# Attention and two MLPs: from natural layout and two phases to a transposed layout with the phases interleaved

## The chip, the cores and the metric

The kernel runs on one core of a Trainium2 chip. The core has a matrix engine, TensorE (PE in the profile, its weight loads are PEld), a vector engine VectorE (DVE), a scalar engine ScalarE (ACT), GpSimd (POOL) and SyncE (SP), which here only starts transfers. Each engine works through its own queue in order and waits for the others on semaphores. Operands lie in SBUF (128 partitions); matmuls write to PSUM (8 banks of 2 KB in each partition). The metric is the device time of one execution in microseconds (us), the median of three runs: 1796.31 us before (1793.86 to 1797.29).

## The reference

Attention over 4 batches of 12 heads, 448 tokens, head size 64; then two residual MLPs of width 768 with 3072 hidden features, the second behind a low-rank mixing over the tokens. All is fp32.

```python
q_n, k_n = rmsnorm(q, g_q), rmsnorm(k, g_k)
scores = q_n @ k_n.T / sqrt(64);  attn = softmax(scores);  out = attn @ v   # for each of 48 heads
x = out with heads side by side                                           # (4, 448, 768)
xn = (x - mean) / sqrt(var + 1e-6) * g_ln
x = x + relu(xn @ w_ch1) @ w_ch2                                          # first MLP
u = x + (x.T @ U @ V).T                                                   # rank 32, over the tokens
out = u + relu(u @ w_ch1') @ w_ch2'                                       # second MLP
```

## The kernel before

**Products in three parts.** [...] ACT makes the high part by a copy to fp32r, DVE the low part by subtracting it. Scores, both MLPs and the mixing work in this way. The last product of attention (exponentials times v, L322) is plain fp32.

**Two blocks.** `attention` runs first, for all 48 heads, then `mlps`. Between them all engines meet. The 448 tokens are cut into 4 groups of 112 (token = 4p + i), and x (`x_all`) is kept with tokens on partitions ("natural").

**Attention.** A step of its software pipeline works on several heads: squares of q and k on POOL (L249), their sums on DVE (L486), the root by a power on POOL (L267), k scaled (L271) and transposed on PE (L333), split by ACT (L389) and DVE (L469). q comes transposed from memory and is split in the same way (L396, L476), high and low part stacked to 128 rows, so that a tile of scores takes two products of 448 columns, against `k_hi` and `k_lo` (L296, L297), four tiles a head. DVE takes the maximum of each row (L444), ACT the exponential with the sum of the row (L372). PE transposes the exponentials, 16 pieces a head in four groups (L308), ACT and DVE copy them out (L382, L463), PE multiplies them with v (L322), and DVE scales by the inverse of the sum into `x_all` (L505). The loops are hardware loops over pairs of heads.

**MLPs.** Eight stages, one for each batch and MLP, each over 24 blocks of 128 hidden features. `hidden` (L733) makes a block (18 products), ACT and DVE split it (L817, L932), and `output` (L750) adds its contribution to six PSUM banks `y_ps`, which hold the output of the whole stage (18 products). Two banks `h_ps` carry everything else. Weights come by two transfers of 384 KB for each block (L98, L99) and are split by ACT (L781, L782) and DVE (L844, L845). Input and output of a stage change the layout: x is transposed in before the stage (L669; L658 for the first), the finished `y_ps` banks are copied out and transposed back in the next stage (L680), and DVE adds them to x (L891). The mixing of tokens lies beside blocks 9 to 21 of a stage (L698, L706). Layer norm uses DVE's statistics instructions on natural rows.

PE's order in a stage is written out: hidden block j + 1, then what is beside block j, then output of block j.

Of the kernel before, what the change touches and what calls it, by code (L numbers as in the profile page):

```python
# [12 lines left out]
ds = bass.ds  # L21


def mixer_kernel(nc, q, q_t, k, v, g_q, g_k, g_ln, w1a, w2a, u_lr, v_lr, w1b, w2b, out):
    B, H, S, D = q.shape
    DM = H * D
    FF = w1a.shape[1]
    R = u_lr.shape[1]
    NI = 4
    TP = S // NI  # L30
    J = B * H
    DC = DM // P
    FC = FF // P
    HALF = DM // 2
    HH = H // 2
    NW = 4
    AHEAD = NW - 1
    RD = P // R
    assert TP * NI == S and DC * P == DM and FC % NW == 0 and D * 2 == P


    q_h = q.rearrange("b h (p i) d -> (b h) p i d", i=NI)
    k_h = k.rearrange("b h (p i) d -> (b h) p i d", i=NI)
    qt_h = q_t.rearrange("b h d s -> (b h) d s")
    v_h = v.rearrange("b h (p i) d -> (b h) p i d", i=NI)
    out_t = out.rearrange("b (p i) d -> b p i d", i=NI)

    with ExitStack() as ctx:
# [3 lines left out]
        def ps(name, shape, c=ctx):  # L52
            return c.enter_context(nc.psum_tensor(name, shape, F32))
# [4 lines left out]
        x_all = sb("x_all", [TP, J, NI, D])  # L58
        ident = sb("ident", [P, P])

        w1_raw = sb("w1_raw", [P, NW, DC, P])
        w2_raw = sb("w2_raw", [P, NW, DM])
        w1_hi, w1_lo = sb("w1_hi", [P, NW, DC, P], F32R), sb("w1_lo", [P, NW, DC, P], F32R)
        w2_hi, w2_lo = sb("w2_hi", [P, NW, DM], F32R), sb("w2_lo", [P, NW, DM], F32R)
        in_nat = sb("in_nat", [TP, NI, DM])
        stats = sb("stats", [TP, NI, 2, 6])
        moments = sb("moments", [TP, NI, 2])
        var_eps = sb("var_eps", [TP, NI])  # L70
        rstd = sb("rstd", [TP, NI])
        g_col = sb("g_col", [P, DC])
        u_sb = sb("u_sb", [TP, NI, RD, R])
        v_raw = sb("v_raw", [P, S])
        v_st = sb("v_st", [P, S], F32R)
        w_in = [sem(f"w_in{r}") for r in range(NW)]
        small_in, vhi_ok, v_ok = sem("small_in"), sem("vhi_ok"), sem("v_ok")
        w_free = sem("w_free")
        w_hi_done = sem("w_hi_done")
        w_lo_done = sem("w_lo_done")  # L80
# [24 lines left out]
def attention(nc, ctx, sb, ps, sem, env):  # L105
# [12 lines left out]
    with ExitStack() as own:  # L118
# [45 lines left out]
        def head(pair, n):  # L164
            return 2 * pair + n
# [825 lines left out]
```

## Time and profile before

| | us |
|---|---|
| median of 3 runs | 1796.31 |
| lowest, highest | 1793.86, 1797.29 |
| span of the profiled execution | 1794.6 |
| PE busy | 1766.4 (98%) |
| DVE busy | 913.4 (51%) |
| ACT busy | 706.3 (39%) |
| POOL busy | 202.1 (11%) |

The time of the profiled execution itself is not listed apart from its span; the runs' median lies 1.7 us above the span. An engine is busy while one of its instructions runs; instructions of one engine can overlap, so that durations in a row are longer than the distance from start to start. The distance is what a sum over many instructions needs. The chain of waits that ends last lies on PE for most of the MLPs.

### The profile page before, as it was taken

Reading aid. Unit: us, or ns where it says so; the run is one execution under the profiler, and the core shown is the slowest. Engines: PE = TensorE matmul, PEld = TensorE weight load, DVE = VectorE, ACT = ScalarE, POOL = GpSimd, SP = SyncE. Lnnn points to the kernel's source line nnn. Section 1 sums busy time; section 2 is a strip of 40 time slices with the busy share of each in tenths; the row PEclk is TensorE's granted clock in tenths of the full one; section 3 lists DMA queues with packets and bytes.
Section 4 is the critical chain, followed back from the end, with each engine's and each line's share of the span. In section 5 each row is a group of like instructions: output and inputs, shape, how many; then the busy total and the mean of one; then the engine's idle time right before and its main releaser. Section 6 shows DMA issues by size and latency. Waiting matters only on the chain.

```text
span 1794.6 us, 29017 instructions
## 1 busy us (share of the span) xinstructions
PE 1766.4 (98%) x10272; PEld 1655.9 (92%) x10272; DVE 913.4 (51%) x1595; ACT 706.3 (39%) x1268; POOL 202.1 (11%) x201
## 2 busy tenths in 40 slices
PE   6999999999999999999999999999999999999998
PEld 5999999899999999999999999999999999999997
DVE  7999999743344444444444444444433433343332
ACT  5777777522333323332333233323222322232221
POOL 6666666000000000000000000000000000000000
PEclk9999999999999999999999999999999999999999
DMA  2222224233333233333333333332433333333320
GB/s 73 69 69 72 68 71 139 87 106 116 113 106 103 93 111 101 106 106 106 105 108 100 102 100 106 106 106 89 138 121 106 97 131 121 106 99 128 121 88 31
DMA packets 205744, 180.41 MB, mean 101 GB/s; under 512 B 12497, under 2 KB 179281, under 8 KB 205649
## 3 DMA queue, kind: packets, MB, share of 16 engines
q1 hardware_dynamic: 203280, 173.51, 30.3%
q10 hardware_dynamic: 2368, 5.51, 0.8%
q8 instruction: 75, 1.23, 0.3%
q14 instruction: 21, 0.16, 0.0%
HBM read 173.48 MB, written 5.51 MB: 100 GB/s over the span
## 4 chain that ended last, share of the span: by engine, by line
PE 80%; DVE 0%; issue 0%; ACT 0%
PE h_ps L733 39%; PE y_ps L750 38%; PE h_ps L680 1%; PE h_ps L669 1%; PE h_ps L698 1%; PE h_ps L706 0%; PE y_ps L658 0%; DVE in_nat L891 0%; ACT in_hi L786 0%; DVE in_lo L854 0%; DVE in_lo L851 0%; DVE y_t L927 0%
## 5 line engine op out<-in xcount | busy, mean ns | idle before, releaser
L844 DVE TENSOR_TENSOR w_lo<-w_raw,w_hi 128x768 fp32r<-128x768 f32 x190 | 182.0, 958 | 674.0 <-ACT w_hi L782 674.0
L750 PE MATMUL y_ps<-h_hi,w_hi 128*128 128x448 f32 x1152 | 424.4, 368 | 0.0
L733 PE MATMUL h_ps<-in_hi,w_hi 128*128 128x448 f32 x1152 | 415.9, 361 | 3.1 <-DVE in_lo L851 1.1
L733 PE MATMUL h_ps<-in_hi,w_lo 128*128 128x448 f32 x1152 | 417.9, 363 | 0.0
L750 PE MATMUL y_ps<-h_hi,w_lo 128*128 128x448 f32 x1152 | 417.8, 363 | 0.0
L750 PE MATMUL y_ps<-h_lo,w_hi 128*128 128x448 f32 x1152 | 417.7, 363 | 0.0
L733 PE MATMUL h_ps<-in_lo,w_hi 128*128 128x448 f32 x1152 | 417.4, 362 | 0.0
L781 ACT ACTIVATE w_hi<-w_raw 128x768 fp32r<-128x768 f32 x189 | 159.7, 845 | 538.1 <-PE y_ps L750 538.1
L817 ACT ACTIVATE h_hi<-h_ps 128x448 fp32r<-128x448 f32 x192 | 104.7, 545 | 380.1 <-PE h_ps L733 338.5
L733 PEld LDWEIGHTS h_ps<-in_hi,w_hi 128*128 128x128 f32 x1152 | 215.6, 187 | 19.1 <-DVE in_lo L851 1.5
L733 PEld LDWEIGHTS h_ps<-in_lo,w_hi 128*128 128x128 f32 x1152 | 216.2, 188 | 15.8
L750 PEld LDWEIGHTS y_ps<-h_lo,w_hi 128*128 128x128 f32 x1152 | 216.7, 188 | 14.0
L750 PEld LDWEIGHTS y_ps<-h_hi,w_hi 128*128 128x128 f32 x1152 | 215.9, 187 | 13.5
L750 PEld LDWEIGHTS y_ps<-h_hi,w_lo 128*128 128x128 f32 x1152 | 216.1, 188 | 13.0
L733 PEld LDWEIGHTS h_ps<-in_hi,w_lo 128*128 128x128 f32 x1152 | 216.1, 188 | 12.4
L845 DVE TENSOR_TENSOR w_lo<-w_raw,w_hi 128x768 fp32r<-128x768 f32 x190 | 180.7, 951 | 0.0
L322 PEld LDWEIGHTS av_ps<-v_nat,e_t 112*112 112x112 f32 x1536 | 172.7, 178 | 5.2
L322 PE MATMUL av_ps<-v_nat,e_t 112*112 112x64 f32 x1536 | 174.2, 257 | 0.0
L782 ACT ACTIVATE w_hi<-w_raw 128x768 fp32r<-128x768 f32 x189 | 156.4, 827 | 0.0
L932 DVE SCALAR_TENSOR_TENSOR h_lo<-h_ps,h_hi 128x448 fp32r<-128x448 f32 x192 | 118.9, 619 | 71.6 <-ACT h_hi L817 70.9
L372 ACT ACTIVATE e_nat<-scores,nbias,rs_all 112x448 f32<-112x448 f32 x192 | 138.0, 721 | 40.3 <-DVE nbias L452 40.2
L444 DVE TENSOR_REDUCE nmax<-scores 112x1 f32<-112x448 f32 x192 | 113.2, 615 | 4.3 <-PE scores L297 1.6
(90 smaller groups left out, 1407.3 us busy)
## 6 DMA issues: line engine op xcount, KB each, us to landing
w_raw<-in_moe_w_ch SPq DMA_DIRECT2D x384, 384.0 KB, 3.8
qk_raw<-in_q SPq DMA_DIRECT2D x48, 112.0 KB, 2.0
qk_raw<-in_k SPq DMA_DIRECT2D x48, 112.0 KB, 2.1
qt_raw<-in_q_t SPq DMA_DIRECT2D x48, 112.0 KB, 2.5
v_nat<-in_v SPq DMA_DIRECT2D x48, 112.0 KB, 2.0
out<-o_nat ACTq DMA_DIRECT2D x12, 336.0 KB, 5.0
out<-in_nat ACTq DMA_DIRECT2D x4, 336.0 KB, 3.1
u_sb<-in_moe_U SPq DMA_DIRECT2D x4, 56.0 KB, 2.5
```

Of the source, the lines that this page charges most:

```text
L322: last = nc.tensor.matmul(av_ps[:TP, m * D:(m + 1) * D], e_t[:, m, c, :], v_nat[:, slot, c, :], start=(c == 0), stop=(c == NI - 1))
L372: nc.scalar.activation(e_nat[:, i, :], scores[i][:TP, :S], ACT.Exp, bias=nbias[:, i:i + 1], scale=rs_all[:, ds(g, 1), i:i + 1].rearrange(" ...
L444: nc.vector.reduce_max(nmax[:, i:i + 1], scores[i][:TP, :S], axis=AX, negate=True).then_inc(rawmax_done, 1)
L669: last = nc.tensor.transpose(h_ps[c % 2][:, i * TP:(i + 1) * TP], in_nat[:, i, c * P:(c + 1) * P], ident[:TP, :TP])
L733: last = nc.tensor.matmul(h_ps[j % 2][:, :S], w[:, j % NW, c, :], x[:, c, :], start=(c == 0 and t == 0), stop=(c == DC - 1 and t == 2))
L750: last = nc.tensor.matmul(y_ps[c][:, :S], w[:, j % NW, c * P:(c + 1) * P], x[:, j % 2, :], start=(j == 0 and t == 0), stop=(j == FC - 1 an ...
L781: nc.scalar.activation(w1_hi[:, r], w1_raw[:, r], ACT.Copy)
L782: nc.scalar.activation(w2_hi[:, r], w2_raw[:, r], ACT.Copy).then_inc(w_hi_done, 1)
L817: nc.scalar.activation(h_hi[:, j % 2, :], h_ps[j % 2][:, :S], ACT.Relu).then_inc(hhi_done, 1)
L844: nc.vector.tensor_tensor(w1_lo[:, r], w1_raw[:, r], w1_hi[:, r].bitcast(F32), ALU.subtract)
L845: nc.vector.tensor_tensor(w2_lo[:, r], w2_raw[:, r], w2_hi[:, r].bitcast(F32), ALU.subtract).then_inc(w_lo_done, 1)
L932: nc.vector.scalar_tensor_tensor(h_lo[:, j % 2, :], h_ps[j % 2][:, :S], 0.0, h_hi[:, j % 2, :].bitcast(F32), ALU.max, ALU.subtract).then_i ...
```

## The change

The kernel is written anew. Its parts:

- **Layout.** x is kept transposed (features on partitions, tokens along the row) from the attention to the output, which is stored transposed. The host lays q, k, v, the weights and the output out differently (`laid_out`): q, k and v of two heads come in one transfer, and a weight block in one transfer of 384 KB with rows of 3 KB.
- **Attention in pairs of heads.** Two heads share the 128 rows of `q_hi`, `q_lo`, `k_hi`, `k_lo`. A tile of scores is six products, three for each head, each over 64 rows. Exponentials are normalised on POOL before they are transposed. Transposed exponentials are split in high and low part (`et_hi`, `et_lo`), v too, its parts side by side as 128 columns; a product gives the head's result in one half of the partitions and the correction by v's low part in the other, which ACT copies across and DVE adds.
- **Units.** A stage is 48 units of 18 products: 4 groups of 6 hidden blocks and then 6 output blocks, each over these 6. An output unit's bank is added to x by DVE. Three banks rotate.
- **Order.** One walk for all engines: 72 steps of attention (8 steps a pair), then a step ahead of each unit until the 206 steps are done. MLP stages of batch 0 run beside the attention of later batches. No hardware loops are left.
- **Layer norm** by products with a matrix of 1/768 and with a column of it, squares on ACT and sums on POOL.
- **`WHOLE = 0`** means that no pair uses plain fp32 exponentials.

```diff
-        attention(nc, ctx, sb, ps, sem, locals())
-        mlps(nc, ctx, sb, ps, sem, locals())
...
+    PER = 8
+    TURN_LAG = VALUE_LAG = 2
+    WHOLE = 0
+    STEPS = PER * (NP_ + 1) + TURN_LAG + VALUE_LAG + 2
+    ALONE = PER * (PB + 3)
+    NR = 3
+    NB = 3
+    NE = 3
...
+        m_ps = ps("m_ps", [P, NB, 512])
+        s_ps = ps("s_ps", [P, 2, 512])
+        et_ps = [ps(f"et_ps{i}", [P, 512]) for i in range(2)]
+        av_ps = ps("av_ps", [P, 512])
...
+        def score_of(n):
+            t, i = divmod(n, PER)
+            return (t, i // 2) if 0 <= t < NP_ and i % 2 == 0 else None
+        def turn_of(n):
+            t, i = divmod(n - PER - TURN_LAG, PER)
+            return (t, i // NI, i % NI) if 0 <= t < NP_ else None
...
+        SQUARES, ROOT, Q_SPLIT, K_NORM, TURN_K = 1, 2, 3, 3, 6
+        LN_MEAN, LN_SQUARE, LN_VAR, LN_RSTD, LN_IN = 37, 38, 42, 43, 44
...
+        def walk(start, step, unit):
+            start()
+            for k in range(-ALONE, K):
+                if k + ALONE < STEPS:
+                    step(k + ALONE)
+                unit(k)
...
+                def normalise(t, i):                                   # POOL
+                    pool.wait_ge(rinv_done, NI * t + i + 1)
+                    for h in range(2):
+                        e = e_nat[:, t % 2, h, i, :]
+                        nc.gpsimd.tensor_scalar(e, e, rinv[:, t % 2, h, i:i + 1], 1.0, ALU.mult,
+                                                ALU.mult).then_inc(nrm_done, 1)
...
+                def score(t, i):                                       # PE
...
+                    wait(pe, exp_done, 2 * (m - 1 if score_alone(t, i) else m))
+                    to = score_bank(t, i)
+                    for a, b in ((q_hi, k_hi), (q_hi, k_lo), (q_lo, k_hi)):
+                        for h in range(2):
+                            rows = slice(h * D, (h + 1) * D)
+                            last = nc.tensor.matmul(to[:, h], a[rows, t % 2, i * TP:(i + 1) * TP], b[rows],
+                                                    start=a is q_hi and b is k_hi, stop=a is q_lo)
...
+                def turn_e(t, h, c):                                   # PE
+                    if c == 0:
+                        pe.wait_ge(nrm_done, PER * t + PER - 1 + h)
+                    to = bank("e", t, h, c)
+                    for i in range(NI):
+                        last = nc.tensor.transpose(to[:TP, i * TP:(i + 1) * TP], e_nat[:, t % 2, h, i, c * TP:(c + 1) * TP],
+                                                   ident[:TP, :TP])
...
+                def value(t, h, c):                                    # PE
...
+                    for e in (et_hi, et_lo):
+                        last = nc.tensor.matmul(value_bank(t, h), v_st[:, t % 2, h, c, :], e[:, j % NE, :],
+                                                start=c == 0 and e is et_hi, stop=c == NI - 1 and e is et_lo)
...
+                def step(n):                                           # PE
+                    if (at := turn_of(n)):
+                        turn_e(*at)
+                    if (at := score_of(n)):
+                        score(*at)
+                    if (at := prep_of(n)) and at[1] == TURN_K:
+                        turn_k(at[0])
+                    if (at := value_of(n)):
+                        value(*at)
...
+                def step(n):                                           # ACT
+                    if (at := turn_of(n)):
+                        e_high(*at)
+                    if (at := score_of(n - 1)):
+                        exponential(*at)
+                    if (at := prep_of(n)):
+                        if at[1] == Q_SPLIT:
+                            q_high(at[0])
+                        if at[1] == TURN_K:
+                            k_high(at[0])
...
+                def step(n):                                           # DVE
+                    if (at := turn_of(n)) and not whole(at[0]):
+                        e_low(*at)
+                    if (at := score_of(n)):
+                        maximum(*at)
+                    if (at := score_of(n - 3)):
+                        inverse(*at)
...
+                def unit(k):                                           # PE, its products
...
+                    pe.wait_ge(wlo_done, k + 1)
+                    wait(pe, m_free, k - NB + 1)
...
+                    for c in range(DC):
+                        if hidden and r == 0:
+                            pe.wait_ge(inlo_done, DC * s + c + 1)
+                        if not hidden and a == DC and c >= DC - 2:
+                            pe.wait_ge(m_free, k - DC + c + 1)
+                        for n, (a_w, x) in enumerate(((w_hi, x_hi), (w_hi, x_lo), (w_lo, x_hi))):
+                            last = nc.tensor.matmul(to[:, :S], a_w[:, k % NR, c * P:(c + 1) * P], x[:, c, :],
+                                                    start=c == 0 and n == 0, stop=c == DC - 1 and n == 2)
```

## Rows read from the trace of the kernel before

**Rows 1.** The page: busy time of each engine, and PE's granted clock in 40 slices.
```profile
PE 1766.4 (98%) x10272; PEld 1655.9 (92%) x10272; DVE 913.4 (51%) x1595; ACT 706.3 (39%) x1268; POOL 202.1 (11%) x201
...
PEclk9999999999999999999999999999999999999999
```
**Rows 2.** Stretches: start:end us, length, busy us of each engine, PEclk, DMA, GB/s.
```profile
40.00:330.00 290.00, 290.00 (x2637) 277.46 (x2636) 276.23 (x671) 227.12 (x534) 173.06 (x168) 1.00 0.28 79
...
344.50:1784.80 1440.30, 1437.24 (x7348) 1343.71 (x7345) 595.95 (x838) 453.88 (x680) 3.02 (x3) 1.00 0.32 106
1784.80:1794.60 9.80, 3.86 (x25) 2.41 (x24) 4.71 (x9) 0.00 (x0) 0.00 (x0) 1.00 0.44 140
```
**Rows 3.** Timeline of PE and chain of waits in MLPs: start, us, what, count.
```profile
510.06 0.37 PE L733 MATMUL h_ps<-in_hi,w_lo 128*128 128x448 f32 x1
510.27 0.55 PE L669 MATMUL h_ps<-ident,in_nat 112*128 112x112 f32 x4
510.58 0.45 PE L750 MATMUL y_ps<-h_hi,w_hi 128*128 128x448 f32 x1
510.87 0.36 PE L750 MATMUL y_ps<-h_lo,w_hi 128*128 128x448 f32 x1
...
534.84 3.61 PE y_ps L750 x18
```
**Rows 4.** Timeline in the attention: weight loads of two score products.
```profile
318.97 0.18 PEld L296 LDWEIGHTS scores<-k_hi,q_st 128*112 128x112 f32 x1
...
319.07 0.18 PEld L297 LDWEIGHTS scores<-k_lo,q_st 128*112 128x112 f32 x1
```
**Rows 5.** Timeline of DVE and ACT in the attention, at 201 us.
```profile
200.95 0.15 DVE L452 TENSOR_TENSOR nbias<-nmax,rs_all 112x2 f32<-112x2 f32 x1
201.01 0.16 DVE L495 TENSOR_SCALAR edn<-esum 112x4 f32<-112x4 f32 x1
201.40 0.62 DVE L463 COPY e_t<-et_ps 112x448 f32<-112x448 f32 x1
...
201.33 0.72 ACT L372 ACTIVATE e_nat<-scores,nbias,rs_all 112x448 f32<-112x448 f32 x1 [0.42 <-DVE nbias L452]
...
202.05 0.72 ACT L372 ACTIVATE e_nat<-scores,nbias,rs_all 112x448 f32<-112x448 f32 x1
```
**Rows 6.** Groups by line, 100 to 300 us; last from page: count | busy, mean ns.
```profile
L444 DVE TENSOR_REDUCE nmax<-scores 112x1 f32<-112x448 f32 x123 | 72.5, 614 | 1.9
L267 POOL TENSOR_TENSOR rs_all<-qk_ms,m_half 112x8 f32 x23 | 44.9, 1952 | 51.1 <-DVE qk_ms L488 51.1
L271 POOL TENSOR_TENSOR kn<-qk_raw,rs_all 112x256 f32<-112x256 f32 x62 | 36.7, 612 | 5.8 <-POOL rs_all L267 5.3
L382 ACT ACTIVATE e_t<-et_ps 112x448 f32<-112x448 f32 x61 | 33.1, 542 | 21.9 <-PE et_ps L308 20.0
L249 POOL TENSOR_TENSOR qk_sq<-qk_raw 112x512 f32<-112x512 f32 x31 | 32.2, 1040 | 0.0
L486 DVE TENSOR_REDUCE qk_ss<-qk_sq 112x8 f32<-112x512 f32 x30 | 20.3, 675 | 0.0
...
L844 DVE TENSOR_TENSOR w_lo<-w_raw,w_hi 128x768 fp32r<-128x768 f32 x190 | 182.0, 958 | 674.0 <-ACT w_hi L782 674.0
```
**Rows 7.** Timeline of the start: first DVE work, first transposes, two score products.
```profile
3.43 0.69 DVE L425 TENSOR_TENSOR first_sq<-qk_raw 112x512 f32<-112x512 f32 x1 [3.43 <-DMA qk_raw<-in_k]
...
8.55 0.98 PE L333 MATMUL kt_ps<-ident,kn 112*128 112x112 f32 x4 [8.55 <-DVE kn L436]
...
18.28 0.57 PE L297 MATMUL scores<-k_lo,q_st 128*112 128x448 f32 x1
18.65 0.57 PE L296 MATMUL scores<-k_hi,q_st 128*112 128x448 f32 x1
```
**Rows 8.** Transfers: what, queue, count, KB each, median us to landing.
```profile
w_raw<-in_moe_w_ch SPq DMA_DIRECT2D x384, 384.0 KB, 3.8
qk_raw<-in_q SPq DMA_DIRECT2D x48, 112.0 KB, 2.0
```

More of the change, by code:

```diff
@@ L238, in _, with store @@
+                def store(b, c, k):
+                    sp.wait_ge(m_free, UN * (B + b) + UN - DC + c + 1)
+                    sp.dma_start(out_t[b, c], x_t[:, b, c, :]).then_inc(out_done, 16)
+                walk(start, step, unit)
+                store(B - 1, DC - 1, K)
+                sp.wait_ge(out_done, 16 * B * DC)
             @block.gpsimd
@@ L282, in _, with unit @@
+                def unit(k):
+                    b, r = ln_for(k)
+                    if b is not None and LN_SQUARE <= r < LN_SQUARE + DC // 2:
+                        for c in range(2 * (r - LN_SQUARE), 2 * (r - LN_SQUARE) + 2):
+                            add_squares(b, c)
+                    if b is not None and r == LN_VAR:
+                        root_var(b)
+                walk(start, step, unit)
             @block.tensor
@@ new lines, in mean, with variance @@
+                def mean(b):
+                    pe.wait_ge(xsum_done, (PB - 1) * (b + 1))
+                    nc.tensor.matmul(bank("mean", b)[:, :S], mean_w[:], xsum[:], start=True, stop=True).then_inc(te_done, 1)
+                def variance(b):
+                    pe.wait_ge(xsq_done, (DC - 1) * (b + 1))
+                    to = bank("var", b)
+                    for i in range(NI):
+                        last = nc.tensor.matmul(to[:TP, i:i + 1], xsq[:, i * TP:(i + 1) * TP], ones_c[:],
+                                                start=True, stop=True)
+                    last.then_inc(te_done, 1)
@@ L354, in _ @@
+                walk(start, step, unit)
             @block.scalar
             def _(act):
-                for half in range(2):
-                    for c, g in enumerate((g_q, g_k)):
-                        act.dma_start(g2[half * D:(half + 1) * D, c:c + 1],
-                                      g.rearrange("(d o) -> d o", o=1)).then_inc(g_in, 16)
-                act.wait_ge(const_ok, 1)
-                nc.scalar.activation(esum[:1, 0, :1], m_half[:1, :1], ACT.Exp)
-                act.wait_ge(gqk_ok, 2)
@@ L366, in exponential @@
-                def exponential(pair, n, i):
-                    if not real(pair, n):
-                        return
-                    g, slot = head(pair, n), n % 2
-                    act.wait_ge(max_done, 2 * g + i // 2 + 1)
-                    wait(act, te_done, NI * g + i - NI + 1)
-                    nc.scalar.activation(e_nat[:, i, :], scores[i][:TP, :S], ACT.Exp, bias=nbias[:, i:i + 1],
-                                         scale=rs_all[:, ds(g, 1), i:i + 1].rearrange("p a c -> p (a c)"), accum_out=esum[:, slot, i:i + 1]).then_inc(exp_done, 1)
@@ L977 @@
-def kernel(**inputs):
     import concourse.bacc as bacc
```

1385 lines of the change are left out of this document (641 added, 744 removed).

## The prediction

> **What bounds the kernel now.** The page comes first. TensorE (PE) is busy for 98% of the span, at full clock in every slice [rows 1]. The table of stretches shows that this holds in both halves of the program: in the attention, 40 to 330 us, PE is busy without a gap while VectorE (DVE) is busy 95% of it; in the two MLPs, 344.5 to 1784.8 us, PE is busy for 1437.2 of 1440.3 us, DVE for 596 and ScalarE (ACT) for 454 [rows 2]. So only fewer PE microseconds make this kernel faster, and hiding one phase in the other brings nothing by itself: PE is the full engine in both. The timeline of PE gives the prices. A product of 448 columns takes a slot of 0.20 us; 18 of them, what a block of 128 hidden features costs in one direction (a "unit"), take 3.61 [rows 3]. Four fp32 transposes and the product behind them take from 510.27 to 510.87; from the product ahead (510.06) that is 0.81 for two products' slots, so the four cost 0.41, of which 0.09 is the slower first product (0.29 in place of 0.20) [rows 3]. 384 units at 3.60 us are 1382.4 us of the 1440.3; the other 57.9 are the transposes in and out of the natural layout and the token mixing.
>
> **The change, part by part.** The profiled execution has a span of 1794.6 us; the median of the runs is 1796.3, so I add 1.7 to a span.
>
> *The units* stay 384 with 18 products each: 1382.4 us. The accumulation moves to DVE adds (one for each output unit, 0.62 us by the 448-element copy of [rows 5]), beside 3.6 us of PE: nothing. Their banks rotate over three; the product that needs the last hidden block is the 16th of its unit, 3.0 us after the block was done, against 0.54 for the high part and 0.62 for the low part: hidden, with 1.8 to spare.
>
> *Transposes.* x stays transposed from the attention to the output, so the transposes in and back with their y copies go. What remains beside the units: for each of three batches a mean product, four small variance products and four transposes, about 2.0 us (6); for each of four batches the mixing: 8 groups of transposes at 0.41 at most, 16 products of 384 columns at 384/448 of a slot and 6 of a whole one, 7.2 us (29). Together 35 in place of 57.9.
>
> *Attention on PE.* A pair of heads has 32 transposes of exponentials in 8 groups (3.3 us with their switches), 4 for k (0.4), 16 value products of 448 columns (3.2, in place of 64 fp32 products), and 24 score products with 64 rows each. For these the trace has no row. They come as head 0 and head 1 in turn, on the two halves of the rows and into two banks. Upper bound: one slot each, 4.8 us. Lower bound: a slot for two, 2.4 us. The weight loads would allow the lower: two stand 0.10 us apart [rows 4], so two fit in a slot. The two products share neither rows nor bank nor result, so I take 2.4, and keep 4.8. Going from halves back to whole products may cost what a change of kind costs now (0.29 in place of 0.20 [rows 3]); I take 0.09 for each of 60 score groups (5), between nothing and twice that.
> [...]
>
> *What overlaps.* PE, ACT, DVE and GpSimd (POOL) each walk one written-out order: 72 steps of attention alone, then a step ahead of each of units 0 to 133. Beside units fall 15 pairs of scores (15 x 2.4 = 36), 16.25 of turns (16.25 x 3.3 = 54), 15 of k (6) and 16.5 of values (53), with the changes 154 us of PE work. A step and a unit are 4.75 us of PE. DVE has 1.8 of attention (14.7, below, over 8 steps), 0.96 for the low weights [rows 6] and 0.62 for the bank in it, ACT about 2.8 with as many parts, POOL 2.2: all have room. A score waits for the exponentials of the one before, two units back; they end some 2 us earlier. So I count no waits there.
>
> *The 72 steps alone* decide the case, because there PE waits. In steady state a pair has on DVE 8 low parts (0.55 apart), 4 maxima over 896 elements (0.61 for 448, 0.68 for 512 [rows 6], so 1.04), 4 bias products, 4 times 0.39 for the inverse [rows 5], a sum of 1024 (1.16) and five of about 0.6: 14.7 us. But the order makes a longer loop over two steps: low part 0.62, maximum 1.04, bias to the start of the exponential 0.38 (200.95 to 201.33 [rows 5]), two exponentials at 0.72, then ACT's next high part 0.54 [rows 6], for which DVE waits; with 0.1 of hand-over 4.1 us. Four loops are 16.4; ACT's q copy and two corrections lie in the loop as well, 1.6. POOL has 8 normalisations of 448, which by 0.61 for 256 and 1.04 for 512 elements [rows 6] are 0.93 each (7.5; there is no row with one input, half is possible), squares 1.9, a root of 16 at twice the 1.95 for 8 (3.9), k 1.0, the split of v 2.4, the sum of x 0.9, so 17.7 at most, and it waits for DVE once. The first transposes of a pair follow its last normalisation directly: 0.9. That is 18.9 a pair, with 14.7 (DVE alone) and 21 (POOL with its wait) as ends.
> Start: the first transfer now brings 688 KB for a pair; 384 KB take 3.8 us and 112 KB 2.0 [rows 8], so 5.8; it lands at 6.5, where the kernel before began its squares at 3.4 [rows 7]. Squares, sum, root, k, four transposes at half clock (0.98 [rows 7]), k's parts and the first scores at half clock lead to the first maximum at about 19; pair 0's four scores and pair 1's preparation, 12 us on POOL, then its four normalisations, put step 10 at 36. Steps 10 to 71 are 62/8 x 18.9 = 146. In the last 11 of them lies the layer norm of batch 0 with its centring (2.9 on DVE), squares (ACT and POOL in turn), a root that ACT waits for behind a pair's root (up to 7), and six scalings and splits: 16 beyond the slack. So unit 0 starts at 198, where it now starts at 344.5.
>
> *End.* No transposes back; the last add (0.6) and a transfer of 224 KB (about 3): 4.5, against 9.8 now [rows 2].
>
> Sum: 198 + 1382.4 + 154 + 35 + 4.5 = 1773.9; with the 1.7 outside the span the time is 1775.6, forecast as 1775, 1.2% below the 1796.3 of now.
>
> **The rivals.**
> *Score products one after another.* PE then has 2.4 us more in each of 15 pairs beside units, 36: 1811, slower by 0.8%. It decides the sign from 21 of these 36 us up, that is when a group of six takes 0.35 us more than the 0.6 I took. [...] Chance 0.22.
> [...]
> *The 72 steps are slower*: POOL is the bound with 21 us a pair (16 more), or PE, busy for half of these steps, is granted the half clock there as in the first 20 us, where a slot took 0.37 [rows 7]. The forecast's 9.3 us of PE in a pair would become 18, at the edge. About 20 more: 1795, no change. Chance 0.15.
> *The 72 steps are quicker*: the normalisations cost half and the loop is looser than I think; 16 us a pair (22 less) and 9 less for the norm: 1744. Chance 0.18.
> *The forecast*, 1757 to 1793: chance 0.45.
>
> **How the numbers follow.** A measurement of this kernel can tell about 0.2% (3.6 us) from no change, so faster is below 1792.7 and slower above 1799.9. The forecast and the quicker case are faster (0.63); of the slower start a third is faster, a third the same, a third slower; of the scores in turn 0.1 is faster, 0.15 the same, the rest slower. That is 0.69 faster, 0.08 the same, 0.23 slower after rounding, with a part of the slower side for waits between units, which I count at nothing and which cost 13 us at 0.1 us in each of 134 steps. The range that leaves out a tenth on each side goes from 1740 to 1813; the likeliest case's own is 1757 to 1793.
>
> **What would show it.** The changed kernel's first product of a unit at about 198 us; two records of score products, of heads 0 and 1, that start less than 0.1 us apart; a score group of six in 0.6 us, not 1.2; a period near 4.75 us of units with steps up to about the 134th, and 3.60 behind it with no idle PE; in the steps alone, ACT waiting for the bias and DVE for the high parts at PE busy half of the time; POOL's normalisation near 0.93. I am wrong if unit 0 starts before 180 or after 215, if PE idles by more than 1% behind it, or if the score groups take over 0.8 us.

## The result and the profile after

The changed kernel takes 1850.97 us (median of 4 runs, 1845.94 to 1852.02) where the kernel before took 1796.8 on the same chip: ratio 1.0294, 95% interval 1.0277 to 1.0311. The forecast was 1775 with a range of 1740 to 1813; it was wrong in sign and size. The profiled execution has a span of 1849.3, 75.4 above the forecast's 1773.9. (Where the diffs below change a kernel's line count, its line numbers move by a few.)

The page after, the rows that answer to [rows 1]:

```profile
PE 1749.8 (95%) x8976; PEld 1553.0 (84%) x8976; DVE 1052.1 (57%) x1640; ACT 744.6 (40%) x1372; POOL 408.1 (22%) x413
...
PEclk9787899999999999999999999999999999999999
```

Its table of stretches: the steps alone, units 0 to 133 with a step each, the other 250 units, the end (columns as in [rows 2]):

```profile
40.00:207.00 167.00, 118.46 (x585) 80.38 (x585) 119.35 (x240) 98.75 (x224) 113.93 (x127) 0.78 0.15 43
207.40:905.80 698.40, 674.89 (x3632) 592.00 (x3631) 469.94 (x763) 332.05 (x661) 263.06 (x253) 0.99 0.30 94
905.80:1846.10 940.30, 940.30 (x4697) 870.80 (x4695) 444.16 (x602) 299.20 (x453) 8.14 (x6) 1.00 0.34 110
1846.10:1849.30 3.20, 0.15 (x1) 0.00 (x0) 0.62 (x1) 0.00 (x0) 0.00 (x0) 1.00 0.19 72
```

PE's busy time fell by only 16.6 us, and 99.5 us of the span now lie outside it, 48.5 of them in the steps alone from 40 us on and 23.5 in the second stretch. Held against the forecast's terms:

```
                          forecast   after   more
unit 0 starts at            198      207.4    9.4
units 0 to 133, steps       642      698.4   56
250 units and what's left   929      940.3   11.3
end                           4.5      3.2   -1.3
```

The 56 are of three kinds. PE's timeline of a step with scores between two units shows the first:

```profile
301.47 0.36 PE L573 MATMUL m_ps<-in_hi,w_lo 128*128 128x448 f32 x1
301.67 0.55 PE L452 MATMUL et_ps<-ident,e_nat 112*112 112x112 f32 x4
302.15 0.46 PE L443 MATMUL s_ps<-k_hi,q_hi 64*112 64x448 f32 x2
302.44 0.36 PE L443 MATMUL s_ps<-k_lo,q_hi 64*112 64x448 f32 x2
302.64 0.37 PE L443 MATMUL s_ps<-k_hi,q_lo 64*112 64x448 f32 x2
302.94 0.47 PE L472 MATMUL av_ps<-et_hi,v_st 112*128 112x448 f32 x1
303.25 0.36 PE L472 MATMUL av_ps<-et_lo,v_st 112*128 112x448 f32 x1
```

The two halves do run in one slot (each row holds two records). But going into halves costs 0.48 from the transposes to the first score, against 0.31 from four transposes to a whole product in [rows 3]; the group takes 0.79 with a slower first product; and the next whole one again has 0.31 to its successor. From a unit's last product to the next unit's first, PE takes 1.99 us with a score group and 1.01 without: 0.98 for a group, where the forecast had 0.6 + 0.09. Over 60 groups that is 17 us. (By the periods of whole units, 5.49 and 4.46 us, it is 1.03, but these hold some of the longer slots of the third kind.) The forecast had priced the change into halves and out too low.

The second is waiting, about 30 of the 56 (56 less 17 for the groups and 9 for the slot, below). What units take beyond the usual period of their kind adds up to 30 us too, nearly all of it in some 17 units, most of them about 8 units (one pair) apart. Of the waits of 207 to 905 us (who waited for whom: total, times, longest), four rows with larger totals stand above these three; ACT's wait for a weight transfer is the one that the forecast had no place for:

```profile
...
ACT w_hi L587 <- DMA w_raw<-in_w: 80.4, 13, 7.4
DVE h_lo L888 <- ACT h_hi L710: 50.5, 48, 2.4
POOL xsum L371 <- DVE x_t L789: 40.7, 3, 32.7
```

ACT should not wait for weights that have three buffers. The chain of waits around one of the 13 shows why it did, and further down, how the layer norm's root (L385) stands behind a pair's (L333) (start, us, what):

```profile
402.18 1.25 POOL e_nat L359 x2
403.44 0.70 POOL v_st L347 x2
404.14 0.07 issue
404.21 2.26 POOL v_st L351 x2
406.51 0.04 issue
406.54 0.33 SPq L256
406.87 0.05 issue
406.92 0.64 SPq L259
407.56 0.04 issue
407.61 5.94 DMA w_raw<-in_w
...
414.32 0.53 ACT h_hi L710
...
431.19 2.91 POOL rs L333
434.10 0.98 POOL rstd L385
435.10 0.64 ACT sq L635
```

Read it upwards: ACT's work waits for a weight transfer; that was issued at 407.6 because SP issues in order, and ahead of it stood the transfers of a later pair (L256, L259), which waits until POOL has split the pair's v out of the same buffer (L351). Once free, the 896 KB of the pair go out first and the 384 KB of weights land 5.94 us after issue; 3.0 is the page's median.

The third is the slot. Behind the attention, the chain of waits of after shows units of 18 products:

```profile
1504.27 3.64 PE m_ps L573 x18
...
1516.25 3.65 PE m_ps L573 x18
```

3.65 where [rows 3] had 3.61. By the starts in nanoseconds a product follows the last after 202.7 ns on average late in the program, in a pattern that repeats within a unit (203, 202, 203, 199, 207); in the kernel before it is 200.2 (198, 201, 201). PE is busy without a gap in both, at granted clock 1.00. A second pattern (207, 207, 206) fills 37 of units 0 to 133 and 9 of the 250 behind them, so that the mean over units 0 to 133 is 203.9. Over all 384 x 18 products the mean is 203.1 against 200.1: 21 us, 9 of them in the second stretch.

### The profile page after: what moved, and what is told of

Its sections match the earlier page's. It is cut to its first block, busy times and chain, and to the rows that moved or that the text cites. A ratio compares the mean times of both kernels' runs of the same rounds, so it can differ in the third digit from the quotient of the medians.

```text
span 1849.3 us, 23410 instructions
## 1 busy us (share of the span) xinstructions
PE 1749.8 (95%) x8976; PEld 1553.0 (84%) x8976; DVE 1052.1 (57%) x1640; ACT 744.6 (40%) x1372; POOL 408.1 (22%) x413
## 4 chain that ended last, share of the span: by engine, by line
PE 76%; POOL 6%; DVE 6%; DMA 4%; issue 3%; ACT 3%; SPq 1%; ACTq 0%; POOLq 0%; DVEq 0%
PE m_ps L573 67%; DMA w_raw<-in_w 4%; PE av_ps L472 2%; PE et_ps L452 2%; POOL e_nat L359 2%; PE s_ps L443 2%; ACT e_nat L604 2%; POOL v_st L351 1%; POOL rs L333 1%; DVE et_lo L777 1%; POOL v_st L347 1%; DVE nmax L758 1%; DVE x_t L789 1%; PE et_ps L512 1%; PE et_ps L501 1%
## 5 line engine op out<-in xcount | busy, mean ns | idle before, releaser
L573 PE MATMUL m_ps<-in_hi,w_hi 128*128 128x448 f32 x1152 | 425.8, 370 | 0.0
L573 PE MATMUL m_ps<-h_hi,w_hi 128*128 128x448 f32 x1152 | 424.3, 368 | 0.0
L573 PE MATMUL m_ps<-in_lo,w_hi 128*128 128x448 f32 x1152 | 423.9, 368 | 0.0
L573 PE MATMUL m_ps<-in_hi,w_lo 128*128 128x448 f32 x1152 | 423.7, 368 | 0.0
L573 PE MATMUL m_ps<-h_lo,w_hi 128*128 128x448 f32 x1152 | 421.6, 366 | 0.0
L573 PE MATMUL m_ps<-h_hi,w_lo 128*128 128x448 f32 x1152 | 421.6, 366 | 0.0
L573 PEld LDWEIGHTS m_ps<-in_lo,w_hi 128*128 128x128 f32 x1152 | 218.6, 190 | 18.3 <-issue 0.6
L573 PEld LDWEIGHTS m_ps<-in_hi,w_hi 128*128 128x128 f32 x1152 | 218.5, 190 | 18.3 <-issue 0.6
L573 PEld LDWEIGHTS m_ps<-in_hi,w_lo 128*128 128x128 f32 x1152 | 218.3, 189 | 18.1
L573 PEld LDWEIGHTS m_ps<-h_lo,w_hi 128*128 128x128 f32 x1152 | 217.0, 188 | 17.1
L777 DVE TENSOR_TENSOR et_lo<-et_ps,et_hi 112x448 fp32r<-112x448 f32 x192 | 118.5, 617 | 42.2 <-ACT et_hi L616 42.0
```

The costliest lines, as they stand in the source:

```text
L573: last = nc.tensor.matmul(to[:, :S], a_w[:, k % NR, c * P:(c + 1) * P], x[:, c, :], start=c == 0 and n == 0, stop=c == DC - 1 and n == 2)
L777: nc.vector.tensor_tensor(et_lo[:, e % NE], bank_of("e", t, h, c)[:TP, :S], et_hi[:, e % NE].bitcast(F32), ALU.subtract).then_inc(empty_of ...
```

## The experiments

Three theories of the loss were put against rivals: SP's queue; the halves; and the slot, set by where tiles lie in memory. (Each expectation names its own two theories A and B.) For the steps alone, the forecast's loop over two steps was tested. "Unit 0" and "134" below are the starts of these units.

**a1_weights_first.** SP issues the weights of a unit ahead of the pair's transfers.

```diff
-                walk(start, step, unit)
+                start()
+                for k in range(-ALONE, K):
+                    unit(k)
+                    if k + ALONE < STEPS:
+                        step(k + ALONE)
```

> Edit: SyncE's queue takes each unit's weight transfer ahead of the attention step's transfer of a head pair, nothing else. Theory A (the waits between units come from SyncE: it stands at the pair's transfer until POOL has split v, so the next weights are issued late and land behind 900 KB, and ACT, in order, holds everything behind them): about 2 us in each of 13 pairs go, 1851 becomes 1822 to 1830, and ACT's wait for weights falls from 80 us to under 20. Theory B (the waits are a symptom of POOL or ACT being late anyway): within 5 us of 1851, the wait only gets another name.

Measured: 1824.75, ratio 1.0157 (1.014 to 1.0173), 26 less than after. Units 0 to 133 take 670.6 instead of 698.4, and ACT's wait for weight transfers falls from 80.4 us to 3.6 (209 to 880 us). The waits now begin:

```profile
POOL e_nat L363 <- DVE rinv L776: 314.1, 50, 9.2
ACT h_hi L714 <- PE m_ps L577: 155.2, 70, 3.8
```

Theory A holds, with its size. About 8 us of waits are left in this stretch by the units' periods, some 6 of them at the two layer norms, where the norm's root stands behind a pair's.

**a2_max_first.** DVE takes the maximum ahead of the low part of the exponentials.

```diff
-                    if (at := turn_of(n)) and not whole(at[0]):
-                        e_low(*at)
...
+                    if (at := turn_of(n)) and not whole(at[0]):
+                        e_low(*at)
```

> Edit: in a step DVE takes the maximum of the scores before the low part of the exponentials, in place of after it. Theory A (the 72 steps alone are bound by the loop maximum - bias - two exponentials - high part - low part - maximum): the loop opens, a pair takes 15 to 17 us in place of about 19, unit 0 starts at 180 to 190 in place of 207, time 1826 to 1834. Theory B (they are bound by POOL: squares, wait for DVE's sum, root, normalisation): unit 0 starts at 203 or later, time above 1845.

Measured: 1863.0, ratio 1.0368 (1.035 to 1.0386), 12 slower than after; unit 0 at 222.2. The pairs' roots on POOL (count, durations, first and last start), in after and here:

```profile
L333 POOL TENSOR_TENSOR rs<-qk_ms,m_half x8: 2909/2910/2915, 39.3 to 185.0; 112x16 f32<-112x16 f32 x8
```

```profile
L333 POOL TENSOR_TENSOR rs<-qk_ms,m_half x7: 2909/2909/2914, 39.6 to 170.9; 112x16 f32<-112x16 f32 x7
```

The seven stand 21.9 us apart here. In after, four pairs from 57.74 to 137.88 take 20.0 each and the last gap holds the layer norm. Taking the low part out of what I held to be the loop made the loop longer: the loop of the forecast isn't the one that runs. Theory B's numbers fit, but its cause isn't shown by that: in after POOL is busy for only 113.9 of the 167 us.

**a3_whole6.** Batch 0's exponentials aren't split and its values are whole fp32 products.

```diff
-    WHOLE = 0
+    WHOLE = 6
```

> Edit: the exponentials of batch 0 (six pairs) are multiplied in plain fp32, without high and low parts. Theory A (DVE, ACT and POOL in one loop bound the steps alone, PE has room): each of six pairs saves eight low parts from that loop (0.6 us each, of which half is on the path) and POOL's split of v, 2 to 3 us a pair: unit 0 starts at 190 to 195, time 1833 to 1840. Theory B (PE at the granted half clock is the bound there; a plain fp32 product takes four times a slot): unit 0 starts at 207 or later, time 1850 to 1870.

Measured: 1825.21, ratio 1.0156 (1.0139 to 1.0172). A pair takes 16.0 us in the steps alone and unit 0 starts at 184.3, 23 earlier; units 0 to 133 are unchanged (699.7). That is theory A's side, and more than its range. The stretches 40 to 120 and 40 to 184.3:

```profile
40.00:120.00 80.00, 77.23 (x391) 34.38 (x390) 53.94 (x111) 52.68 (x129) 58.62 (x61) 1.00 0.18 53
40.00:184.30 144.30, 120.76 (x577) 61.22 (x576) 97.42 (x189) 88.11 (x209) 100.80 (x106) 0.86 0.16 47
```

The split of batch 0's exponentials costs 23 us of the steps alone. The granted clock is 1.00 in the first, where PE was busy for 77.2 of 80 us, and 0.78 in after's steps, where it was busy for 118.5 of 167. How much of the 23 comes from the work left out on DVE and POOL, and how much from the clock, no run parts.

**b3_keep_busy.** Four idle fp32 products ahead of each turn in the steps alone, to hold the clock up.

```diff
+                    if PER + TURN_LAG + PER * t + NI * h + c < ALONE:
+                        for _ in range(4):
+                            nc.tensor.matmul(to[:, :P], mean_w[:], mean_w[:], start=True, stop=True)
```

> Edit: ahead of each of 62 groups of transposes in the steps alone PE does four more plain fp32 products of 128 columns into the bank that the transposes then overwrite; nothing of the result changes. Theory A (a pair takes 20.0 us in the steps alone because PE is granted the half clock there, 0.72 to 0.81 on average; with whole fp32 exponentials PE was at full clock and a pair took 16.0): full clock from 60 to 200 us, a pair in 17 to 19 us, unit 0 at 195 or earlier, time 1830 to 1840. Theory B (the loop over DVE, ACT and POOL sets the pair's time; fp32 exponentials saved because six pairs have no low parts on DVE): the clock is full but unit 0 starts at 205 to 212, time 1848 to 1860.

Measured: 1866.13, ratio 1.039 (1.0367 to 1.0414), unit 0 at 228.2, a pair 23.5.

```profile
40.00:228.00 188.00, 154.39 (x1060) 125.55 (x1059) 125.81 (x239) 98.60 (x226) 112.84 (x128) 0.92 0.15 41
```

The granted clock rose from 0.78 to 0.92 and the pairs got slower by 3.5 us, outside both expectations. The added products take PE's time themselves (154.4 us busy in place of 118.5), and that time shows up in the pair: PE's work lies in the loop. What the clock alone would bring, without such work, the run doesn't tell.

**c1_inverse_early.** The inverse and the normalisation come a step earlier, on DVE and POOL.

```diff
-                    if (at := score_of(n - 3)):
+                    if (at := score_of(n - 2)):
```

The diff is DVE's; the same line changes in POOL's step, ahead of `normalise`.

> Edit: DVE's inverse of the sums and POOL's normalisation come two steps after the scores in place of three. Theory A (in the steps alone each pair waits once for its last normalisation: PE stood 2.7 us for it at 113 us, then ACT and DVE for PE): a pair takes 17.5 to 18.5 us in place of 20.0, unit 0 starts at 192 to 198, time 1834 to 1842. Theory B (the pair's wait moves elsewhere, to DVE, which now waits for the exponentials): 19.5 us or more a pair, time above 1846.

Measured: 1826.36, ratio 1.0168 (1.0152 to 1.0183). A pair takes 19.4 us, between the two theories, and unit 0 starts at 202.6, 4.8 earlier, so the late normalisation is part of the loop but a small one. The larger gain, 20 us, came in units 0 to 133 (678.4): POOL splits v earlier, SP's queue is held for less, and ACT's wait for weights falls from 80.4 to

```profile
ACT w_hi L587 <- DMA w_raw<-in_w: 45.4, 13, 5.7
```

So it is SP's queue again, from POOL's side.

**b1_heads_in_turn.** The three products of head 0, then the three of head 1.

```diff
-                    for a, b in ((q_hi, k_hi), (q_hi, k_lo), (q_lo, k_hi)):
-                        for h in range(2):
+                    for h in range(2):
+                        for a, b in ((q_hi, k_hi), (q_hi, k_lo), (q_lo, k_hi)):
```

> Edit: the six score products of a group come as three of head 0 and then three of head 1, in place of the two heads in turn. Theory A (the two halves of the rows work at the same time when their products alternate): a group takes about 1.6 us in place of 1.0, 0.6 more in each of 60 groups beside units, time 1880 to 1890. Theory B (the pairs only look simultaneous in the records, the group's price is the change into and out of halves): within 5 us of 1851.

Measured: 1848.39, ratio 1.0295 (1.0277 to 1.0313), as after. PE's timeline:

```profile
300.55 0.55 PE L452 MATMUL et_ps<-ident,e_nat 112*112 112x112 f32 x4
301.03 0.46 PE L443 MATMUL s_ps<-k_hi,q_hi 64*112 64x448 f32 x2
301.32 0.37 PE L443 MATMUL s_ps<-k_lo,q_hi 64*112 64x448 f32 x2
301.52 0.37 PE L443 MATMUL s_ps<-k_hi,q_lo 64*112 64x448 f32 x2
301.83 0.47 PE L472 MATMUL av_ps<-et_hi,v_st 112*128 112x448 f32 x1
```

The group is the same to 0.01 us, though head 1's first product now stands three behind head 0's: the first products of the two heads still start 10 ns apart (3 in after). Theory A's time is refuted, and so is theory B's doubt: six products take 0.79 us, which has no room for six slots of 0.20.

**b2_whole_rows.** Three score products over all 128 rows.

```diff
-                    for a, b in ((q_hi, k_hi), (q_hi, k_lo), (q_lo, k_hi)):
-                        for h in range(2):
-                            rows = slice(h * D, (h + 1) * D)
-                            last = nc.tensor.matmul(to[:, h], a[rows, t % 2, i * TP:(i + 1) * TP], b[rows],
-                                                    start=a is q_hi and b is k_hi, stop=a is q_lo)
+                    for a, b, h, first, end in ((q_hi, k_hi, 0, True, True), (q_hi, k_lo, 1, True, False),
+                                                (q_lo, k_hi, 1, False, True)):
+                        last = nc.tensor.matmul(to[:, h], a[:, t % 2, i * TP:(i + 1) * TP], b[:],
+                                                start=first, stop=end)
```

> Edit: a score group is three products over all 128 rows (the two heads' scores are not kept apart, so the scores are not the reference's), as many slots as three simultaneous pairs but with no change into halves. The step with scores measured 1.03 us more than one without, for three slots of 0.20. Theory A (the rest, 0.43, is the change into halves and back): about 0.4 less in each of 60 groups, 24 us, time 1824 to 1830, and the transposes ahead of the scores take 0.31 us in place of 0.48. Theory B (the rest is the wait for a new group's operands and bank, whatever the rows): within 6 us of 1851.

Measured: 1840.32, ratio 1.0238 (1.0222 to 1.0254), 10.7 less. From a unit's last product to the next one's first, a score step takes 1.61 us instead of 1.99: 0.38 for a group is what going into halves and out costs, 23 us over the 60 groups beside units. (A whole unit takes 5.06 instead of 5.49, with longer slots in the second.) Only 10.7 came out. Units 0 to 133 took 689.7 instead of 698.4, as ACT waited for weights 87.6 us in place of 80.4: the faster units ran into SP's queue. So the price of the halves (theory A of the expectation) is right for PE though its time is missed, as SP's queue eats the gain.

**a4_memory.** The units' moving operands (in and h) stand behind the weights in memory.

```diff
         x_t = sb("x_t", [P, B, DC, S])
-        in_hi, in_lo = ...
-        h_hi, h_lo = ...
         w_raw = sb("w_raw", [P, NR, DM])
         w_hi, w_lo = sb("w_hi", [P, NR, DM], F32R), sb("w_lo", [P, NR, DM], F32R)
...
+        in_hi, in_lo = ...
+        h_hi, h_lo = ...
```

> Edit: only the place of four tiles in SBUF changes, the units' inputs and hidden blocks lie behind the weights in place of ahead of them. A product slot measures 0.2029 us in the changed kernel where it was 0.2000 before, also late in the program where nothing else runs, which is 20 us over 6912 products. Theory A (the longer slot comes from where operands lie): slots of 0.2000 us, time 1828 to 1834. Theory B (it comes from the long unrolled instruction stream or from the bank rotation): slots of 0.2029 us, time within 4 us of 1851.

Measured: 1845.64, ratio 1.0277 (1.026 to 1.0295), 5.3 less; products 202.2 ns apart, 17 slots 3.44. Between the two theories: placement does something, but little as yet. The second pattern of after (207, 207, 206) is gone from all units here, and the mean over all units is 202.4 in place of 203.1.

**b5_three_edits.** a1, a3 and a4 together, and one step less alone (ALONE = PER * (PB + 3) - 1).

```diff
-    ALONE = PER * (PB + 3)
+    ALONE = PER * (PB + 3) - 1
```

> Edit: weights ahead of the pair's transfer in SyncE's queue, plain fp32 exponentials for batch 0, the units' operands behind the weights in SBUF, and 71 in place of 72 steps alone. Measured one at a time the first three took 26, 26 and 5 us. Theory A (they lie in different places, the first beside the units, the second ahead of them, the third in each slot): they add up, with 2 us for the step: 1790 to 1796, 0 to 0.4% below the kernel before. Theory B (they share what they win, since ACT has less slack once one wait is gone): 1800 to 1815.

Measured: 1791.17 (1790.51 to 1791.67), ratio 0.9966 (0.9952 to 0.9979). The steps alone and units 0 to 133:

```profile
40.00:181.20 141.20, 117.33 (x558) 58.81 (x559) 95.49 (x183) 85.16 (x203) 99.07 (x105) 0.86 0.15 43
181.20:848.80 667.60, 666.61 (x3644) 585.82 (x3644) 473.03 (x769) 335.39 (x667) 260.63 (x253) 1.00 0.32 100
```

The savings of the parts add up (26 + 26 + 5 of 60 in all; the step less has the rest), and PE idles for 1 us in units 0 to 133 where it was 23.5.

**c2_four_edits.** b5 with the edit of c1:

```diff
-                    if (at := score_of(n - 3)):
+                    if (at := score_of(n - 2)):
```

> Edit: the three edits and 71 steps of the kernel at 1791, with inverse and normalisation one step earlier. Theory A (the wait of each pair for its normalisation is there at 16.0 us a pair too): 1 to 2 us for each of eight pairs, 1776 to 1784. Theory B (at full clock the pair's time is set by DVE's own work): 1788 to 1793.

Measured: 1801.96, ratio 1.0031 (1.0019 to 1.0043), 11 slower than b5. The chain of waits at unit 36:

```profile
363.43 1.05 POOL qk_sq L342
364.48 4.83 issue
...
369.37 1.26 POOL e_nat L363 x2
370.62 1.10 POOL xsum L375
371.72 0.04 issue
371.77 1.86 PE et_ps L482 x2
```

POOL meets the earlier normalisation before its data are there, stands for 4.83, and the layer norm's sum and PE's mean product stand behind it. Both theories are missed. The edit that gained 25 us on after, 20 of them beside units, costs 11 on b5.

**Where tiles lie: m1_pad, m2_x_last, d1_moving_high, d2_psum_last.** In this order: a pad ahead of all tiles; x behind weights, in and h; in and h behind 141 KB of other tiles (141,312 bytes; h stands behind 141,632 in the kernel before); the units' result banks last. The diff is m1's and d2's.

```diff
+        sb("pad", [P, 12])
         x_t = sb("x_t", [P, B, DC, S])
...
-        m_ps = ps("m_ps", [P, NB, 512])
...
         av_ps = ps("av_ps", [P, 512])
+        m_ps = ps("m_ps", [P, NB, 512])
```

> Edit: 48 bytes of SBUF are left free ahead of all tiles, nothing else moves. Theory A (the slot of 0.2029 us depends on how the operands are aligned): 17 slots, 3.45 us now, measure 3.40 or another value than 3.45. Theory B (it depends on how far weights and inputs lie apart, or on neither): 3.45 us.

> Edit: the order in SBUF is weights, inputs and hidden blocks, x, in place of x, inputs and hidden blocks, weights; all sizes and alignments to 1 KB stay. Theory A (the slot depends on the region in which weights or inputs lie): 17 slots measure 3.40 to 3.43 us, as the kernel with the inputs behind the weights had 3.44. Theory B (on alignment or on neither): 3.45 us.

> The units' moving operands (in and h, high and low parts) lie at 141 to 184 KB of each partition, as in the kernel before, instead of 43 to 86 KB; nothing else is done or ordered differently. If the placement of what a product reads sets its slot, 17 slots of a late unit take 3.40 us instead of 3.45 and the time falls by about 20, to 1831. If not, 1851 and 3.45. I give the first 0.45.

> The three result banks of the units are the last of PSUM instead of the first; nothing else changes. If the slot comes from the banks that a product writes beside those that the vector engines read, 17 slots take 3.40 to 3.44 and the time is 1831 to 1848; if not, 3.45 and 1851. I give the second 0.85.

Measured, one run each: 1852.16, 1847.24, 1853.33, 1849.39; products 202.7, 202.7, 202.8, 202.7 ns apart. The slot stays in all four, as the second theory of each has it: neither the height of the tiles nor the result banks matter. With one run each, times that differ by a few us say nothing.

**d3_best_high.** b5 with d1's placement.

> The kernel of b5_three_edits (1791.2) with the moving operands at 141 to 184 KB. If placement sets the slot, 1791 less 384 units times 0.04: 1775, ratio 0.988. If not, 1791 to 1796, ratio 0.997 to 1.000.

Measured: 1795.45, ratio 0.9991 (0.9982 to 1.0); 202.8 ns. Its second branch, and 4.3 more than b5: this order gives up what a4's had gained.

**d4_exact.** Weights and in parts at about the kernel before's offsets.

```diff
+        w_hi = sb("w_hi", [P, NR, DM], F32R)
+        av_lo = sb("av_lo", [P, S])
...
+        sb("pad_w", [P, 114])
+        w_lo = sb("w_lo", [P, NR, DM], F32R)
...
+        sb("pad_x", [P, 22])
+        in_hi, in_lo = sb("in_hi", [P, DC, S], F32R), sb("in_lo", [P, DC, S], F32R)
```

> [...] If placement of what a product reads sets the slot, the hidden units run at 0.200 and a pair of units takes 7.2 us instead of 7.3, and the time falls to 1831 to 1841. If it does not, 17 slots stay at 3.44 or 3.45 and the time at 1846 to 1853; then the cause lies outside placement. I give the first 0.25.

Measured: 1868.51, one run, 17 slower than after, products 205.9 ns apart. The high weights came to 90,752, as in the kernel before. Small tiles are rounded up to 32 bytes when placed (m1's pad of 48 bytes took 64; from d4's high weights to its low ones 12,304 bytes of tiles took 12,448, where the kernel before has 12,288), so the low weights came to 103,200 instead of 103,040 and the in parts to 165,504 instead of 165,312. Neither branch, but it told more than the others: placement is worth up to 3% of a slot.

**e1_best_aligned.** b5 with d4's order and the pads set so that the addresses are those of before. The diff is against d4's pads.

```diff
-        sb("pad_w", [P, 114])
+        sb("pad_w", [P, 80])
-        sb("pad_x", [P, 22])
+        sb("pad_x", [P, 16])
```

> The kernel of b5_three_edits (1791.2) with the high weights, the low weights and the in parts at the addresses of the kernel before (90,752, 103,040, 165,312 and 176,064 bytes; in d4_exact the low weights were at 103,200 and the in parts at 165,504); nothing else is done or ordered differently. If the addresses that a product reads set its slot, it is 0.200 to 0.201 as before, 17 slots of a late unit take 3.40 to 3.42 us, and the time is 1791 less 384 units of 18 slots times 0.0015 to 0.0022: 1776 to 1781, ratio 0.988 to 0.991. If only the evenness of addresses was at fault in d4_exact, the slot is 0.2022 to 0.2028 and the time 1791 to 1796. I give the first 0.5.

Measured: **1777.58** (1777.49 to 1778.73), ratio 0.9893 (0.9876 to 0.9909). Products are 200.2 ns apart, in a pattern of 197, 202, 201 that is also found in the kernel before. 13.6 us less than b5, on its first branch; 6912 products by 2.1 ns are 14.

**e3_spacing.** b5 with the low weights 12,288 bytes behind the high ones and the moving operands 64 bytes off a multiple of 128, elsewhere in memory.

```diff
+        w_hi = sb("w_hi", [P, NR, DM], F32R)
+        av_lo = sb("av_lo", [P, S])
...
+        sb("pad_w", [P, 80])
+        w_lo = sb("w_lo", [P, NR, DM], F32R)
+        sb("pad_x", [P, 16])
+        in_hi, in_lo = sb("in_hi", [P, DC, S], F32R), sb("in_lo", [P, DC, S], F32R)
```

> The kernel of b5_three_edits (1791.2, slot 0.2022) with the low weights 12,288 bytes behind the high ones instead of 9,216 (68,736 and 81,024), and the moving operands behind them at 90,304, an odd multiple of 64 as in it and in e1_best_aligned, but about 75 KB lower than in e1_best_aligned. Nothing else is done or ordered differently. If the distance of high and low weights together with the odd multiple is what the slot wants, it is 0.200, 17 slots take 3.40 us, and the time is 1777 to 1779. If the offsets themselves matter (the remainder against 4,096, or the upper half of the memory), the slot stays at 0.2015 to 0.203 and the time is 1787 to 1796. I give the first 0.6.

Measured: 1778.27 (1777.58 to 1778.63), ratio 0.9898 (0.9882 to 0.9915); 200.2 ns, the same pattern. Its chain of waits behind the attention, and its stretches:

```profile
1502.67 0.21 PE et_ps L529
1502.87 3.61 PE m_ps L580 x18
```

```profile
181.40:843.00 661.60, 659.99 (x3636) 583.95 (x3635) 471.49 (x768) 335.50 (x667) 260.46 (x253) 1.00 0.32 101
843.00:1773.20 930.20, 930.20 (x4705) 870.87 (x4703) 446.05 (x604) 299.46 (x453) 8.15 (x6) 1.00 0.36 111
```

All placements side by side (addresses in bytes within a partition, as the tiles were placed):

```
kernel                low behind high   in parts at            ns between products
after                 9,216             59,520 = 128n          202.7
m2                    9,216             44,160 = 128n          202.7
d1, d3                9,216             157,824 = 128n         202.8
a4, b5                9,216             88,384 = 128n + 64     202.2
d4                    12,448            165,504 = 128n         205.9
e1, kernel before     12,288            165,312 = 128n + 64    200.2
e3                    12,288            90,304 = 128n + 64     200.2
```

In all of these the high weights are at a multiple of 128 (in m1 every tile stands 64 higher, at 202.7). The best slot was found only with both columns as in the last two lines. The second alone (a4, b5) takes the slot from 202.7 to 202.2 and the second pattern away, 5 us in all; with 12,288 on top it is 200.2, 13 to 14 us more. What 12,288 brings alone, with operands at a multiple of 128, and whether other distances would do, wasn't tried, so these are two good places and not a rule; why they are good stays open. The rivals of a4's expectation, the long instruction stream and the rotation of the banks, are out: e1 and e3 keep both.

## Why the prediction was wrong

- *"So I count no waits there"* is the step that failed most: 30 us. It followed the exponentials from engine to engine, but not SP's queue: I had the pair's 896 KB in the start's sum and never asked what they wait for beside units and what stands behind them. a1 moves one call and gives 26 back. The prediction's own worry, 0.1 us in each step (13 us), had the sign and under half the size; the place was another.
- *The score groups*: two halves share a slot, rightly; the change into them and out was given 0.09 where it is 0.38 (b2). 17 us. I had named 0.8 us a group as the point at which I am wrong; it is 0.79 from the first score to the value product, and 0.17 more ahead of it. In all a group costs 0.98 where I had 0.69, 0.29 more.
- *The units at "1382.4 us"*: 3.65 each in place of 3.60 late in the program and more beside the attention, about 20 us, and the term that I had not put a range on, since no instruction in it changed. But the change replaced all tiles around it. e1 and e3 show it: with the addresses' relation of the kernel before, PE is busy for 930 to 931 us in the 250 units where the forecast had 929.
- *The 72 steps alone*: 18.9 a pair forecast, 20.0 measured. Step 10 came at 32.2, 4 earlier than forecast; the pairs cost 9 more and the layer norm about 20 in place of 16, which makes the 9 us at unit 0. POOL's prices were too high (normalisation 0.93 against 0.64, root 3.9 against 2.91), but the 18.9 used them only for the 0.9 behind a pair's last normalisation; the loop itself was too short. The loop that I described is refuted by a2; b3 and c1 show that PE's time and the normalisation belong to it, a3 that leaving out batch 0's split is worth 4 us a pair, with the clock's share in it. Its full course stays open.
- *Right*: a step without scores (0.81 forecast, 4.46 − 3.65 = 0.81), no idle PE behind unit 134, the end (3.2 against 4.5), the additions on DVE (0.62) hidden.
- *One part of the change*, the split of batch 0's exponentials (`WHOLE = 0`), costs 23 to 26 us (a3). The rest of it, with SP's order and the placement mended and one step less alone, is worth 1.1% on the kernel before: e1 comes within 2.6 us of the forecast's 1775, but by luck in the sums, since a3's shorter start (unit 0 at 181 in place of 198) pays for the halves (17). With the split kept, 1851 less 26 (a1) and 19 (a4's 5.3, e1's 13.6) would be about 1806, an estimate that wasn't run.

## What to carry over

A queue that issues in order belongs in the sum like an engine: of every transfer that is moved or enlarged, ask what it waits for and which later ones stand behind it. When a kernel is rewritten, compare the distance between starts of the unchanged inner products first; if it moved without a gap and at the same clock, move tiles before anything else, keeping operand addresses in the relation of the faster version. And try an edit again once another wait is gone: c1's changed its sign in c2.

## What the runs showed of the hardware

- TensorE's slot depends on where weights and moving operands lie relative to each other: 200.2 to 205.9 ns on average for an fp32r product of 448 columns at granted clock 1.00, in patterns that repeat within a unit. Nobody waits in the profile; only the distance of starts shows it.
- Two products on halves of the rows start together (3 ns apart in after), and do so even if three of one half are issued ahead of the other's (10 ns apart in b1). Going from transposes into halves costs 0.17 us more than into a whole product (0.48 against 0.31), and the change in and out 0.38 in all (b2).
- The mean granted clock of after's steps alone was 0.78, a mix of stretches at 1.00 (60 to 72.5 us) and at 0.50 (84 to 100 us), and 1.00 over 40 to 120 us of a3's, where PE was hardly idle (77.2 of 80); raising it by idle products (b3, 0.92) made the stretch about 20 us longer. In the kernel before a slot took 0.37 from 18.28 to 18.65 us, where the profile gives a granted clock of 1.00 (15 to 20 us), and 0.37 again from 23.62 to 23.99, where it gives 0.50 (23.2 to 26.4 us).
- POOL's product with a column's factor, 112 x 448 with one input, takes 0.64 us (median in after's steps alone), its power of 16 elements a row 2.91.
- A plain fp32 value product of 448 columns takes 0.90 us from its start to the next instruction's in a3 (two records, 99.67 to 100.57 us, granted clock 1.00); the two fp32r products that stand for it in after take 0.51 (302.94 to 303.45). Four plain fp32 products of 128 columns take 0.90 in b3 (105.48 to 106.38, granted clock 1.00); scaled to 448 columns that is 0.79 a product, 3.9 slots of an fp32r one.
